# One block for MLP and experts: 2048 tokens routed under the MLP's last group, two slots of the fullest expert first

## The edit

`mlp` and `experts` become one function `moe` with one block. The attention's store of split w_in changes its order to [piece f, kc]. In the MLP's last group (`ENDQ`, 256 columns) the rows of group 3 are made at steps f = 1 to 4. Every row of blocks 0 to 15 (2048 tokens, `EARLY` = 16) is stored in two tensors, y_rows and y_early. At steps f = 5 to 12 the 2048 tokens are routed, the fullest expert among them (`star`) is found, the places of its first 256 tokens are made, and its weights are loaded and, from step 12 on, split in eight pieces. The first two slots (`AHEAD` = 2) are those; they are gathered from y_early. The last 256 tokens are ranked, and all other slots are numbered, between the parts of slots 0 and 1; the factors are worked out after that. Slots 0 and 1 share one split of the weights. The experts' weights are then loaded in order 0 to 7, nine loads in all.

```diff
+EARLY = GROUPS[-1][0] // P
+AHEAD = 2
+PIECES = 8
 @ sync
+            for m in range(EARLY):
+                store_rows(m)
+            sp.wait_ge(star_known, 1)
+            load(0, sp.value_load(control[0:1, STAR:STAR + 1], min_val=0, max_val=E - 1))
+            for m in range(EARLY, BLK):
+                store_rows(m)
+            sp.wait_ge(y_step, NG * FC)
+            load(1, 0)
+            sp.wait_ge(gathered[AHEAD % RING], 16)
+            load(2, 1)
+            sp.wait_ge(star_lo_dve, PIECES // 2)
+            sp.wait_ge(star_lo_pool, PIECES // 2)
+            load(3, 2)
 @ gpsimd
+            pool.wait_ge(places_early, 1)
+            for t in range(AHEAD):
+                gather(t)
+            for j in range(1, PIECES, 2):
+                piece_lo(pool, nc.gpsimd, j, star_lo_pool)
+            pool.wait_ge(places_done, 1)
+            gather(2)
+            gather(3)
 @ tensor
+            for q in range(NG):
+                for f in range(FC):
...
+                    if q == ENDQ and f == 6:
+                        early_ranks()
+                    if q == ENDQ and f == 11:
+                        early_places()
+                output_group(q, FC - 1)
             x_transposed(0, 0)
+            for m in blocks(ENDQ):
+                rows_and_logits(ENDQ, m)
+            for t in range(AHEAD):
+                slot(t, t, True)
+            pe.wait_ge(factor_done, 1)
 @ scalar
+                    if q == ENDQ and f >= 12:
+                        piece_hi(f - 12)
...
+            split_x(0)
+            for m in blocks(ENDQ):
+                copy_row(m)
+            piece_hi(4)
+            piece_hi(5)
+            relu(0, 0)
+            piece_hi(6)
+            split_h(0, 0)
+            piece_hi(7)
 @ vector
+                    if q == ENDQ and f == 5:
+                        early_choice()
+                    if q == ENDQ and f == 6:
+                        star_choice()
+                    if q == ENDQ and f == 7:
+                        early_rank()
+                    if q == ENDQ and f == 8:
+                        early_selection()
+                    if q == ENDQ and f == 9:
+                        early_lanes(0, EARLY // 2)
+                    if q == ENDQ and f == 10:
+                        early_lanes(EARLY // 2, EARLY)
+                        early_fill()
+                    if q == ENDQ and f == 12:
+                        early_tokens()
+                    if q == ENDQ and f in (13, 15):
+                        piece_lo(dve, V, f - 13, star_lo_dve)
...
             split_x(0)
+            for m_ in blocks(ENDQ):
+                sum_logits(m_)
+            late_choice()
+            piece_lo(dve, V, 4, star_lo_dve)
+            late_rank()
+            first_slots()
+            split_h(0, 0)
+            all_slots()
+            piece_lo(dve, V, 6, star_lo_dve)
+            split_h(0, 1)
+            late_fill()
+            split_x(1)
+            late_tokens()
+            controls()
+            shift_and_gate()
+            factors()
+            slot(1, 1, True)
```

More of the change, by code:

```diff
@@ new lines, in moe @@
+        key, star, two_star, nt, cum, base8, one8 = (
+            on_x_T(n, [P, E]) for n in ("key", "star", "two_star", "nt", "cum", "base8", "one8"))
+        nti = on_x_T("nti", [P, E], I32)
+        kmax = on_x_T("kmax", [P, 1])
+        place_token = on_x_T("place_token", [P, SLOTS], I32)
+        first_sum = on_x_T("first_sum", [P, SLOTS])
+        t8 = on_g_top("t8", [P, COLS, E])
+        per_token = on_g_top("per_token", [P, 13, COLS])
+        m, sume, amin, z, ez, den, factor, rank, start, lane, inner, keep, rest = (per_token[:, n, :] for n in range(13))
@@ L676, in mlp @@
         row_ps = psum("row_ps", [P, 2, 512])
+        xt_ps = y_ps[0][:].rearrange("p (c q) -> p c q", c=KC)
+        he_ps = [y_ps[1], y_ps[2]]
+        ht_ps = [h_ps[:, g, :].rearrange("p (c q) -> p c q", c=4) for g in range(2)]
+        oe_ps = [y_ps[3][:], row_ps[:, 0, :], row_ps[:, 1, :]]
+        rank_early = row_ps[:, 0, 0:E * EARLY].rearrange("p (e n) -> p e n", e=E)
+        place_early = row_ps[:, 0, 256:256 + 2 * AHEAD]
+        count_early = row_ps[:, 1, 0:E]
+        rank_late = row_ps[:, 1, 0:E * (COLS - EARLY)].rearrange("p (e n) -> p e n", e=E)
+        count_all = row_ps[:, 1, 32:32 + E]
+        token_ps = row_ps[:, 0, 0:2 * SLOTS]
+        factor_ps = row_ps[:, 1, 64:64 + 3 * SLOTS]
         gates_in = sem("gates_in")
@@ L696, in mlp @@
         row_copied = sem("row_copied")
-        row_out = con["row_out"]
+        row_out = [sem(f"row_out{p}") for p in range(2)]
         logits_out = sem("logits_out")
         tokens_set = sem("tokens_set")
[L701 to L751, removed]
@@ L769, in _ @@
[L769 to L813, removed]
-                    hi, lo = (w[:, f, d * P:(d + 1) * P] for w in (w_out_hi, w_out_lo))
-                    for m, (w, g) in enumerate(((hi, g_hi), (hi, g_lo), (lo, g_hi))):
-                        last = pe.matmul(y_ps[d][:, 0:cols], w, g[f % 2][:, 0:cols],
-                                         start=(f == 0 and m == 0), stop=(f == FC - 1 and m == 2))
-                last.then_inc(y_step, 1)
[L820 to L824, removed]
-                    if q >= 1 and f >= 2 and f % 2 == 0 and f // 2 <= len(blocks(q - 1)):
-                        rows_and_logits(q - 1, blocks(q - 1)[f // 2 - 1])
-                output_group(q, FC - 1)
-            for m in blocks(NG - 1):
-                rows_and_logits(NG - 1, m)
@@ L1065, in experts, with pieces, split_before, blocks @@
         act_on = sem("experts_act_passed")
-        block = ctx.enter_context(nc.Block())
+        def pieces(q):
+            lo, n = GROUPS[q]
+            out = []
+            while n > 0:
+                b, s = divmod(lo, S)
+                m = min(n, S - s)
+                out.append((b, s, m, lo - GROUPS[q][0]))
+                lo, n = lo + m, n - m
+            return out
+        def split_before(q, kc):
+            return sum(KC * len(pieces(p)) for p in range(q)) + kc * len(pieces(q))
+        X_READ = split_before(ENDQ, KC)
+        EARLY_OUT = 64 * (EARLY // 2)
+        ALL_OUT = EARLY_OUT + 32
+        def blocks(q):
+            return range(GROUPS[q][0] // P, (GROUPS[q][0] + GROUPS[q][1]) // P)
+        def width(q):
+            return GROUPS[q][1]
+        def row_at(q, f):
+            if q == 0:
+                return None
+            n = f - 1 if q == ENDQ else f // 2 - 1 if f % 2 == 0 else -1
+            return blocks(q - 1)[n] if 0 <= n < len(blocks(q - 1)) else None
+        def x_of(t, q, kc):
+            return t[:, kc * width(q):(kc + 1) * width(q)]
+        def g_of(t, q, f):
+            return t[:, f % 2 * width(q):(f % 2 + 1) * width(q)]
+        def row_bank(m):
+            return h_ps if m == BLK - 1 else row_ps
         def static(x):
@@ L1190, in _ @@
+            pool.wait_ge(places_done, 1)
+            for p in range(2):
+                pool.wait_ge(row_out[p], ALL_OUT)
+            gather(2)
+            gather(3)
+            pool.wait_ge(control_done, 1)
+            split(2)
+            store(0)
+            gather(4)
+            store(1)
+            for t in range(AHEAD, FULL - RING):
                 split(t + 1)
@@ L1223, in _, with rows_and_logits @@
-            pe.wait_ge(one_hots, 1)
-            pe.wait_ge(tokens_filled, 1)
-            for k in range(COLS):
-                last = pe.matmul(place_ps, in_lane[:, k, :], fill[:, k, :],
-                                 start=(k == 0), stop=(k == COLS - 1))
-            last.then_inc(place_summed, 1)
+            def rows_and_logits(q, m):
+                if m == 0:
+                    pe.wait_ge(gates_in, 64)
+                    pe.wait_ge(ident_copied, 2)
+                if m >= 1 and m < BLK - 1:
+                    pe.wait_ge(row_copied, m)
+                if m == EARLY:
+                    pe.wait_ge(places_early, 1)
+                if m == BLK - 1:
+                    pe.wait_ge(relu_done, NG * FC)
+                c0 = m * P - GROUPS[q][0]
+                for n, d in enumerate((0, 2, 1, 3)):
+                    pe.wait_ge(yt_dve if d >= 2 else yt_act, 2 * q + d % 2 + 1)
+                    j, a = divmod(d, 2)
+                    last = pe.matmul(row_bank(m)[:, j, a * PART:(a + 1) * PART], y_T[:, d, c0:c0 + P],
+                                     marks[:, j, a * 2 * E:a * 2 * E + PART], start=True, stop=True)
+                last.then_inc(row_set, 1)
@@ new lines, in hidden_group @@
+            def hidden_group(q, f):
+                n, cols = FC * q + f, width(q)
+                if n >= 2:
+                    pe.wait_ge(relu_done, n - 1)
+                for kc in range(KC):
+                    if f == 0:
+                        pe.wait_ge(xh_done, split_before(q, kc + 1))
+                        pe.wait_ge(xl_done, split_before(q, kc + 1))
+                    hi, lo = (w[:, f, kc, :] for w in (w_in_hi, w_in_lo))
```

(127 more changed lines are left out.)

794 lines of the change are left out of this document (450 added, 344 removed).

## The program it belongs to

```python
attn = threshold_softmax(q @ k.T * scale, tau) @ v    # 4 batches, 8 heads, 576 x 64
x = attn as [2304, 512]
h = x @ w_in                                          # w_in 512 x 2048
x = (np.maximum(h, 0) ** 2) @ w_out                   # w_out 2048 x 512
logits = x @ w_gate                                   # 8 experts
e_idx = np.argmax(logits, axis=1)
gate_w = softmax(logits)[np.arange(N), e_idx]
eom = sigmoid(x @ w_output_gate)
for e in range(8):
    mask = e_idx == e
    h = np.maximum(x[mask] @ w1[e], 0.0)              # w1 8 x 512 x 1024
    out[mask] = gate_w[mask, None] * eom[mask, e, None] * (h @ w2[e])   # w2 8 x 1024 x 512
```

## The kernel as it stood

| | |
|---|---|
| median of three runs | 1066.56 us |
| the profiled execution's own time | 1065.43 us |
| its span in the profile | 1063.7 us |
| TensorE busy | 1008.9 us, 95% |
| Vector, Scalar, GpSimd busy | 613.9, 597.8, 428.6 us |
| mean granted TensorE clock | 0.983 of full speed |

### Its profile

How to read it: one execution, slowest core, us unless ns; L and a number is a source line. 1 busy time by engine, 2 the same in 40 slices (tenths; PEclk the granted TensorE clock), 3 DMA queues, 4 the chain that set the end, 5 groups by cost and what they waited for, 6 DMA issues and landing times. The chain is left out here.

```text
span 1063.7 us, 19532 instructions
## 1 busy us (share of the span) xinstructions
PE 1008.9 (95%) x6901; PEld 839.9 (79%) x6901; DVE 613.9 (58%) x1159; ACT 597.8 (56%) x924; POOL 428.6 (40%) x725
## 2 busy tenths in 40 slices
PE   7999999999998999999999999999379999999996
PEld 5778778778776888888888888899358888888884
DVE  5878778778775334222322322232667777777773
ACT  4777777777775333222322322233168888888883
POOL 4777777777773000000000000000146766667663
PEclk9999999999999999999999999999679999999998
DMA  4322322322212110010000000000793465510110
GB/s 112 83 52 68 84 51 69 83 52 69 61 29 72 40 50 1 15 26 0 10 21 10 1 20 20 1 21 21 255 335 131 135 228 211 206 39 32 41 39 33
DMA packets 78891, 75.16 MB, mean 71 GB/s; under 512 B 49103, under 2 KB 59855, under 8 KB 78802
## 3 DMA queue, kind: packets, MB, share of 16 engines
q1 hardware_dynamic: 75282, 63.49, 20.1%
q0 software_dynamic: 3520, 10.49, 2.9%
HBM read 64.52 MB, written 10.49 MB: 71 GB/s over the span
## 5 line engine op out<-in xcount | busy, mean ns | idle before, releaser
L915 DVE TENSOR_TENSOR g_buf<-r_buf 128x512 f32<-128x512 f32 (+1 forms) x80 | 51.1, 639 | 235.4 <-ACT r_buf L853 235.4
L853 ACT ACTIVATE r_buf<-h_ps 128x512 f32<-128x512 f32 (+1 forms) x80 | 44.4, 556 | 239.2 <-PE h_ps L799 236.8
L1333 ACT ACTIVATE w_hi<-w_experts 128x2048 fp32r (+1 forms) x110 | 165.4, 1565 | 14.2 <-issue 14.2
L1106 POOL TENSOR_TENSOR w_lo<-w_experts,w_hi 128x2048 fp32r<-128x2048 f32 x22 | 134.8, 6128 | 86.4 <-ACT w_hi L1333 86.4
L1169 POOL MEMSET ones<- 128x128 bf16 x1 | 0.2, 210 | 415.2 <-POOLq L652 415.2
L1106 DVE TENSOR_TENSOR w_lo<-w_experts,w_hi 128x1024 fp32r<-128x1024 f32 (+1 forms) x88 | 150.6, 1753 | 5.9 <-ACT w_hi L1333 5.3
L478 ACT ACTIVATE e_sb<-s_sb,stats,live 128x576 f32<-128x576 f32 x144 | 124.5, 865 | 23.3 <-POOL stats L264 21.8
L799 PE MATMUL h_ps<-x_hi,w_in_hi 128*128 128x512 f32 (+1 forms) x320 | 119.7, 374 | 2.3 <-DVE x_lo L901 2.3
L816 PE MATMUL y_ps<-g_hi,w_out_hi 128*128 128x512 f32 (+1 forms) x320 | 118.0, 369 | 0.4 <-DVE g_lo L920 0.4
L799 PE MATMUL h_ps<-x_hi,w_in_lo 128*128 128x512 f32 (+1 forms) x320 | 117.9, 369 | 0.0
L799 PE MATMUL h_ps<-x_lo,w_in_hi 128*128 128x512 f32 (+1 forms) x320 | 117.8, 368 | 0.0
(11 more groups left out here) (190 smaller groups left out, 2197.9 us busy)
## 6 DMA issues: line engine op xcount, KB each, us to landing
w_experts<-in_moe_w_dram SPq DMA_DIRECT2D x16, 2048.0 KB, 9.8
y_rows<-y_row SPq DMA_DIRECT2D x36, 128.0 KB, 2.4
k_raw<-in_k_dram SPq DMA_DIRECT2D x32, 128.0 KB, 3.1
q_raw<-in_q_dram SPq DMA_DIRECT2D x32, 128.0 KB, 3.0
w_raw<-in_moe_w_in_dram SPq DMA_DIRECT2D x16, 256.0 KB, 3.1
v_nat<-in_v_dram SPq DMA_DIRECT2D x16, 256.0 KB, 2.7
y_T<-in_moe_w_out_dram SPq DMA_DIRECT2D x16, 256.0 KB, 2.6
v_odd<-in_v_dram SPq DMA_DIRECT2D x16, 64.0 KB, 2.4
```

The lines of the kernel that those rows point to most:

```text
L915: V.tensor_tensor(g_buf[:, 0:cols], r_buf[:, 0:cols], r_buf[:, 0:cols], ALU.mult).then_inc(sq_done, 1)
L1106: alu.tensor_tensor(group_of(w_lo, g)[:, c0:c1], raw_group(buf, g)[:, c0:c1], group_of(w_hi, g)[:, c0:c1].bitcast(F32), ALU.subtract).then ...
L1333: nc.scalar.activation(group_of(w_hi, g)[:, c0:c1], raw_group(buf, g)[:, c0:c1], ACT.Copy).then_inc(hi_done, 1)
```

## Measured

Change in run time: -1.2%.

The changed kernel took 1052.43 us (median of four runs, 1050.94 to 1055.28) against 1065.86 us of the kernel before: ratio 0.9877, 95% interval 0.9853 to 0.9901. It is 13.4 us faster; forecast were 1046 us and about 20 us. The profiled execution took 1055.28 us, its span is 1053.5 us; that is the slowest of the four, so the profile shows a gain of 10.2 us where the medians show 13.4.

The account below looks back on a forecast made before the run. TensorE was taken to bound the kernel nearly everywhere, except between MLP and experts. 1066.6 - 32 + 8 + 4 + 2 gave about 1048 us, put at 1046 for possible overlap, between 1037 and 1056.

Parts of the forecast that it names:

- the large term: Boundary between MLP and experts: the change gives back 32 us of the 35.
- The small terms: Charged against the gain: 8 us stalls in slots 0 and 1, 4 us on TensorE, 2 us under the last group.
- That step of the forecast (about 3 us left): Between the last MLP product and slot 0: copy of y, transposes, row matmuls and first gather's split leave about 3 us.
- stalls under the last group: MLP's last group: early_choice and lane comparisons come near or over Vector's 1.95 us idle per step; 2 us stall.
- the 8 us of waits in the first two slots: Slots 0 and 1: late_ranks, the first h_T split and all_places each wait in order, 8 us of stalls.
- the 2 us of half clock that stood at the start of slot 0 before: Kernel before, first expert matmuls: 0.43 us apart against 0.23 later, about 2 us more.
- The 4 us for extra matmuls: TensorE: sixteen early and thirty-six late placement matmuls and the rank products add about 4 us.
- the 2 us taken off because waits might overlap matmuls: Final sum: part of the 8 us may overlap the matmul additions, so 1046 instead of about 1048 us.
- four pieces of low part for Vector beside the slots: Beside slots 0 and 1: Vector does four pieces of w_lo along with routing of the last 256 tokens.
- at 2.5 us each: Beside slots 0 and 1: GpSimd's pieces take roughly 2.5 us each, by the 4.90 us of a 2048-wide one.
- The outcome that would have been slower: Slots 0 and 1: clock stays 0.50, 25 us of matmuls double, stalls reach 15 us, about 1072 us; slower 0.05.

## Afterwards

### Why 20 us were forecast and 13 came

The forecast was 1046 us, between 1037 and 1056, and 1052.43 us were measured: inside the range and 6.4 us above 1046. The way was right, and so was the large term. The small terms missed on both sides.

**The main cause of the gain.** Routing of 2048 of 2304 tokens ran on Vector beside the MLP's last 256 columns, where Vector had been idle 1.95 us of each 2.88 us step. From the MLP's last output, as Vector takes it up, to the first expert matmul it was 33.1 us before (747.07 to 780.19), and it is 2.8 us now (748.32 to 751.12). That step of the forecast (about 3 us left) was right. For stalls under the last group 2 us were put down; the MLP's end came 1.25 us later, from 747.07 to 748.32, of which 0.2 us was there before the group began.

**The term that was too small** is the 8 us of waits in the first two slots. From slot 0's first matmul to slot 2's it is 43.87 us, 17.2 us more than before; the forecast's terms make about 10 us of it: 8 us of waits and 4 us of matmuls, less the 2 us of half clock that stood at the start of slot 0 before. Three idle stretches of TensorE alone are 3.77 + 7.23 + 1.50 = 12.5 us, and the granted clock fell behind the first two (0.66 over two stretches of 10 us), so that the 2 us were not saved either. The 4 us for extra matmuls were too high: rank, place and factor products take 0.1, 0.5 and 0.7 us within the two slots, and those of the first 2048 tokens about 0.8 us in the MLP. The forecast's sum gave 1048 us; the 2 us taken off because waits might overlap matmuls had no row behind them and went the wrong way. And where it counted four pieces of low part for Vector beside the slots, there were two (753.59 and 762.74, 1.22 us each) beside two on GpSimd.

**7.2 us: a flag behind two loads.** SyncE announced expert 0's weights, which it had asked for at 753.7 us, only after it had issued the loads of experts 1 and 2; the two issues of the last of these took 3.51 and 2.54 us of the queue. Scalar waited 7.29 us for the announcement, in front of work for the current slot. With the announcement alone moved ahead of the loads the kernel took 1046.2 us instead of 1052.6; with it between the two loads 1045.9. This wait was in no term of the forecast, which had read no queue that issues transfers. The kernel before issued its second expert's load in 4.20 and 3.33 us as well, but under the routing, done at 761.83, while Scalar split the first weights only at 770.17.

**3.8 us and the half clock behind it: Vector held by GpSimd.** Two tiny routing operations took 1.95 and 2.23 us, to the end of GpSimd's subtraction each time. With zeros written by GpSimd instead of its subtraction of two pieces they took 0.17 us, and the kernel 1047.9 us. The forecast had priced these pieces on GpSimd's side, at 2.5 us each (2.34 to 3.03 measured), and not on Vector's. The Trainium skill, "SBUF — State Buffer", section "Who interferes with whom", says that a Vector instruction with two SBUF inputs, or in a two-port mode such as `tensor_scalar` can enter, and a GpSimd instruction that reads SBUF exclude each other for the whole of the one that came first, and that a GpSimd instruction which only writes does not hold one with two SBUF inputs. The trace agrees: the product with one input in PSUM (0.17 us at 754.72) and the reduction (0.17 us at 754.93) ran under GpSimd's subtraction, the `tensor_scalar` and the operation on star and nt did not; and while GpSimd wrote zeros for 0.96 us, an addition with two SBUF inputs took its 0.18 us.

Both edits together gave 1040.4 us, 12.2 us below the changed kernel: the two waits explain more than the 6.4 us by which the forecast was missed. Its 1046 us is reached with the announcement alone.

**The half clock.** The forecast named it as a way to lose and gave it no term. Behind 3.77 and 7.23 us of idle the matmuls came 0.43 us apart, which is the 1.2 GHz level, against 0.23 us at 2.4 GHz, for 12 and some 4 of them. Filling both stretches with useless matmuls kept the clock at 1.00 there and gave 1.9 us in the medians, but not clear of the runs' spread; what the clock alone costs is not settled.

**The outcome that would have been slower** (stalls of 15 us and half clock through both slots, about 1072 us) came in part: the idle stretches reached 12.5 us, but the clock was back at 1.00 by 768 us and, after its second fall, by 788.5 us.

Spreading the pieces further under the MLP without regard to GpSimd's hold took 1047.6 us: the MLP ended 4.2 us later. With nearly all pieces on Vector and its last w_lo ahead of GpSimd's it took 1040.4 us, the best that computes everything. The same last move alone, in the changed kernel, gave nothing (1052.45 us).

### What to carry to other kernels

When a stretch of work is laid under another, list for each engine's queue, the one that only issues transfers included, what stands ahead of the next thing somebody waits for: a flag for data that has long landed must not stand behind the issue of later transfers. Count a GpSimd subtraction that reads SBUF as time of Vector too, and put it where Vector reads PSUM, reduces or is idle; one input alone did not keep a `tensor_scalar` or a cast from SBUF from being held. Price what is left beside the new work by its waits in order, and look at what the clock does behind each. Two costs in one place can hide each other: with the announcement first, the last low part shortened from 6.28 to 2.29 us moved the time by 0.5 us, within the runs' spread, since slot 2's first matmuls ran at half clock there.

### What the runs showed of the hardware

- The third 2 MB load issued while two were under way took 3.4 to 5.3 us to issue, against 0.4 to 0.6 us for the first two, in all fourteen profiles; the fourth took 2.5 us, 3.33 us in the kernel before.
- Who comes first decides who is held: Vector's 2048-wide subtraction took 2.3 us when it began first, and GpSimd's then 4.7 to 6.7 us; begun second Vector's took 6.1 to 6.6 us, and GpSimd's 4.6 us.
- The length of an idle stretch did not decide the clock by itself. Behind 1.53, 1.63, 1.82 and 1.83 us of idle, each in another kernel, TensorE's matmuls came at half clock; behind 1.50 us in the changed kernel and 1.80 us in two others they did not. What decides it no run here tells.
